# First slot's token list from expert 0's ranks, 16-bit lists, w2's first sum on ScalarE, early calls of GpSimd's functions

### What does this kernel compute?

```python
# attention: 2 x 8 heads, 768 positions, head size 64, window 128, 4 sinks
scores = where(is_sink | in_window, q @ k.T / 8, -1e9); attn = softmax(scores) @ v
# mixture: x [1536, 512], E = 8, w1 [8, 512, 1024], w2 [8, 1024, 512]
logits = x @ w_gate; noisy = logits + log1p(exp(x @ w_noise)) * noise
top2 = the two largest of noisy per token; g = softmax of the two
for e in range(E):
    h = maximum(x[mask_e] @ w1[e], 0)
    out[mask_e] += g[mask_e] * (h @ w2[e])
# dense: w_in [512, 2048], w_out [2048, 512]
h = out @ w_in; result = (h / (1 + exp(-h))) @ w_out
```

### What does the change do?

The rows of slot 0 all belong to expert 0, whose slots begin at 0, so the first list needs only expert 0's ranks: one comparison of 128 x 12 columns and 12 matmuls of one column, ahead of everything on the other experts. The full lists follow, from float16 operands with the token index innermost (the constants `row_c` and `slot_c` are built during attention and at the start), and their matmuls stand in the middle of slot 0's up product. The scale of expert 0's w2 comes from a sum of magnitudes on ScalarE in place of VectorE's maximum, and its top and powers are turned and spread by TensorE ahead of the first gather. All of w1's low half is done before the routing. GpSimd calls its maximum over partitions and an indirect DMA once ahead of their first use. TensorE gets 20 and 14 matmuls of 256 columns in front of the two first up products. `row_col` has two buffers.

```diff
 # constants and buffers
-        tok = sb("tok", [P, NT], F32)
+        row_c = sb("row_c", [P, P, 2 * NT], F16)
+        slot_c = sb("slot_c", [P, P // 4, 2 * NT], F16)
+        tok = sb("tok", [P, 2, NT], F16)
...
-        to_row = carve(NT * P).bitcast(F16).rearrange("p (n r) -> p n r", r=P)
+        to_row = carve(NT * P).bitcast(F16).rearrange("p (r n) -> p r n", n=2 * NT)
+        to_first = carve(NT * P // 2).bitcast(F16).rearrange("p (r n) -> p r n", n=NT)
 # GpSimd
-            pool.sem_inc(w_reduced[0], 1)
-            pool.sem_inc(w_reduced[1], 1)
+            pool.wait_ge(zeros_ready, 1)
+            for n in range(2):
+                pool.partition_all_reduce(w_absr[:, n:n + 1], y_pair[0][:, 0, n:n + 1], P, ABSMAX).then_inc(w_reduced[n], 1)
...
+            pool.indirect_dma_start(y_pair[0][:, 1, 0:E], None, noise,
+                                    bass.IndirectOffsetOnAxis(ap=part_i[:, 0:1].bitcast(U32), axis=0)).then_inc(warmed, 16)
+            pool.wait_ge(xs_stored, 16 * NT)
+            pool.wait_ge(warmed, 16)
+            pool.wait_ge(first_ready, 1)
+            pool.indirect_dma_start(rows[0], None, xs, bass.IndirectOffsetOnAxis(ap=first_token[:].bitcast(U32), axis=0))\
+                .then_inc(gathered[0], 16)
             pool.wait_ge(tokens_ready, 1)
-            pool.wait_ge(xs_stored, 16 * NT)
-            for s in range(3):
-                if s:
-
-                    pool.wait_ge(gathered[s - 1], 16)
+            for s in range(1, 3):
...
 # TensorE
-            pe.wait_ge(onehots_ready, 1)
-            for n in range(2 * NT):
-                last = pe.matmul(TOKEN_ps, to_row[:, n, :], to_slot[:, n, :], start=(n == 0), stop=(n == 2 * NT - 1))
-            last.then_inc(tokens_found, 1)
-            pe.wait_ge(routed, 1)
...
+            turn_tops(3).then_inc(top_turned, 1)
+            pe.wait_ge(first_rows_ready, 1)
+            for t in range(NT):
+                last = pe.matmul(FIRST_ps, to_first[:, :, t], tok[:, 0, t:t + 1], start=(t == 0), stop=(t == NT - 1))
+            last.then_inc(first_found, 1)
+            spread_powers(3).then_inc(powers_spread, 1)
+            for n in range(WARM_FIRST):
+                pe.matmul(S_ps[0][:, 0, 0:2 * P], warm[:, 0:P], warm, start=True, stop=True)
+
+            def find_tokens():
+                pe.wait_ge(onehots_ready, 1)
+                for n in range(2 * NT):
+                    last = pe.matmul(TOKEN_ps, to_row[:, :, n], to_slot[:, :, n], start=(n == 0), stop=(n == 2 * NT - 1))
+                last.then_inc(tokens_found, 1)
...
-                    up(0, 0, 0, h_done, h_lo_ready, True, {2: turn_second, 3: turn_w2_tops, 5: spread_w2_powers})
+                    up(0, 0, 0, h_done, h_lo_ready, True, {2: find_tokens})
...
             up_slot(0, 0, 0, True)
+            for n in range(WARM_SECOND):
+                pe.matmul(SO_ps[:, 1, 0:2 * P], warm[:, 0:P], warm, start=True, stop=True)
+            pe.wait_ge(gathered[1], 16)
+            turn_split(XT_ps[1], rows[1]).then_inc(turned, 1)
+            pe.wait_ge(slots_known, 1)
 # ScalarE
+            def sum_first(n):
+
+                act.wait_ge(first_in[1][n], 16)
+                part = parts(UN)[n]
+                act.activation(w2_first[:, part], stage[1][:, part], ACT.Abs, accum_out=w_part[:, 1, n:n + 1])\
+                    .then_inc(w2_summed, 1)
+
+            act.wait_ge(gated, NT)
+            for n in range(2):
+                sum_first(n)
             act.wait_ge(z_ready, 1)
...
+            for n in range(2, PARTS):
+                sum_first(n)
...
+            act.wait_ge(w_scaled[1], 1)
+            for n in range(PARTS - 1):
+                split_hi_part(1, 0, w2_first, n)
             copy_xT(0)
+            split_hi_part(1, 0, w2_first, PARTS - 1)
+            hidden(0, 0)
             copy_xT(1)
-            split_hi(1, 0, w2_first)
-            hidden(0, 0)
             turn_rows(2, 0)
+            act.wait_ge(routed, 1)
 # VectorE
+                if k == 6:
+                    small_steps.add(dve.tensor_single_scalar(row_c[:], iota_c[:].unsqueeze(2).to_broadcast([P, P, 2 * NT]), -1024.0,
+                                                             ALU.add))
...
-            split_lo(0, 0, 0, [0])
-            measure_first(1, 0)
-
+            split_lo(0, 0, 0, [0, 1])
...
-            split_lo(0, 0, 0, [1, 2])
+            split_lo(0, 0, 0, [2, 3])
...
+            dve.wait_ge(w2_summed, PARTS)
+            send_tops(3, w_part[:, 0, :], w_part[:, 1, :])
...
-            small_steps.add(dve.tensor_tensor(rank[:], RANK_ps, upto[:], ALU.add))
+            step(dve.tensor_tensor(rank[:], RANK_ps, upto[:], ALU.add))
+            step(dve.tensor_tensor(rank[:], rank[:], TOTAL_ps, ALU.subtract))
+            step(dve.scalar_tensor_tensor(first_row[:], member[:, 0, :], -1024.0, rank[:, 0, :], ALU.mult, ALU.add))
+            dve.tensor_tensor(to_first, row_c[:, :, 0:NT], first_row[:].unsqueeze(1).to_broadcast([P, P, NT]), ALU.is_equal)                .then_inc(first_rows_ready, 1)
+            dve.wait_ge(top_turned, 2)
+            powers_of_row()
+            dve.wait_ge(first_found, 1)
+            dve.tensor_copy(first_token[:], FIRST_ps).then_inc(first_ready, 1)
+            dve.wait_ge(powers_spread, 2)
+            scale_first(1)
+
...
-            step(dve.tensor_tensor(to_row, iota_c[:].unsqueeze(1).to_broadcast([P, N2, P]),
-                                   row_f[:].unsqueeze(2).to_broadcast([P, N2, P]), ALU.is_equal))
...
+            dve.tensor_tensor(to_row, row_c[:], row_f[:].unsqueeze(1).to_broadcast([P, P, N2]), ALU.is_equal)
+            small_steps.done()
+            dve.tensor_tensor(to_slot, to_slot, tok[:].rearrange("p k t -> p (k t)").unsqueeze(1).to_broadcast([P, COLS, N2]),
+                              ALU.mult).then_inc(onehots_ready, 1)
...
-            split_lo(0, 0, 0, [3])
...
-            for n in range(1, PARTS):
-                measure_first(1, n)
-            send_tops(3, w_part[:, 0, :], w_part[:, 1, :])
-            dve.wait_ge(top_turned, 2)
-            powers_of_row()
-            dve.wait_ge(powers_spread, 2)
-            scale_first(1)
             split_lo(1, 0, 0)
```

More of the change, by code:

```diff
@@ L201, in build @@
         row_i = sb("row_i", [P, 2 * NT], I32)
-        slot_f = sb("slot_f", [P, 2 * NT], F32)
-        row_f = sb("row_f", [P, 2 * NT], F32)
+        slot_f = sb("slot_f", [P, 2 * NT], F16)
+        row_f = sb("row_f", [P, 2 * NT], F16)
         used[0] = 0
         late_x = [carve(DM).bitcast(F16) for _ in range(3)]
-        to_row = carve(NT * P).bitcast(F16).rearrange("p (n r) -> p n r", r=P)
-        to_slot = carve(NT * COLS).bitcast(F16).rearrange("p (n s) -> p n s", s=COLS)
+        to_row = carve(NT * P).bitcast(F16).rearrange("p (r n) -> p r n", n=2 * NT)
+        to_slot = carve(NT * COLS).bitcast(F16).rearrange("p (s n) -> p s n", n=2 * NT)
+        to_first = carve(NT * P // 2).bitcast(F16).rearrange("p (r n) -> p r n", n=NT)
+        first_row = sb("first_row", [P, NT], F16)
+        first_token = sb("first_token", [P, 1], I32)
         slot_token = sb("slot_token", [P, COLS + 3], I32)
@@ L221, in build @@
         rows = [xT_g[n][:].rearrange("p c t -> p (c t)") for n in range(2)]
-        row_col = sb("row_col", [P, 1], I32)
+        row_col = [sb(f"row_col{n}", [P, 1], I32) for n in range(2)]
         xT = [sb(f"xT{n}", [P, 2 * DC, P], F16) for n in range(2)]
@@ L254, in build @@
         TOKEN_ps = SO_ps[:, 0, 256:256 + COLS]
+        FIRST_ps = SO_ps[:, 0, 300:301]
         H_ps = [S_ps[0], SO_ps]
@@ L283, in build @@
         member_ready, counted = sem("member_ready"), sem("counted")
+        w2_summed, slots_known, warmed = sem("w2_summed"), sem("slots_known"), sem("warmed")
+        first_rows_ready, first_found, first_ready = sem("first_rows_ready"), sem("first_found"), sem("first_ready")
         onehots_ready, tokens_found, tokens_ready = sem("onehots_ready"), sem("tokens_found"), sem("tokens_ready")
@@ L370, in build @@
         ALL = PAIRS * GROUPS
-        WARM, KEEP_WARM = 24, 64
+        WARM, KEEP_WARM, WARM_FIRST, WARM_SECOND = 24, 64, 20, 14
         W1_AT = [9, 11, 13, 16]
@@ L538, in _ @@
                     split_lo_x(t)
+            pool.indirect_dma_start(y_pair[0][:, 1, 0:E], None, noise,
[5 more added lines that the diff above has]
+                .then_inc(gathered[0], 16)
             pool.wait_ge(tokens_ready, 1)
-            pool.wait_ge(xs_stored, 16 * NT)
-            for s in range(3):
-                if s:
-                    pool.wait_ge(gathered[s - 1], 16)
+            for s in range(1, 3):
                 if s == 2:
                     pool.wait_ge(turned, 1)
-                pool.tensor_copy(row_col[:], slot_token[:, s:s + 1]).then_inc(col_ready, 1)
-                pool.wait_ge(col_ready, s + 1)
+                pool.tensor_copy(row_col[s % 2][:], slot_token[:, s:s + 1]).then_inc(col_ready, 1)
+                pool.wait_ge(col_ready, s)
```

(40 more changed lines are left out.)

### What does the profiler show before the change?

The page is one execution under the profiler, slowest core; times in us unless marked ns, Lnnn a source line. Parts: engine busy times, 40 slices in busy tenths (PEclk is TensorE's granted clock), DMA queues, the critical chain, the costliest instruction groups (busy, mean ns, idle before and its releaser), DMA issues.

```text
span 786.5 us, 21564 instructions
## 1 busy us (share of the span) xinstructions
PE 703.6 (89%) x7926; PEld 514.0 (65%) x7927; DVE 507.6 (65%) x913; ACT 308.0 (39%) x538; POOL 161.4 (21%) x218
## 2 busy tenths in 40 slices
PE   6899997705798989999999998698999999999998
PEld 5666665605556757777777776276777677777775
DVE  7767899994567776758484868565766562333332
ACT  3745678703233333324152435143353442222221
POOL 2556577211011011111011111042212000000000
PEclk9867798957989999999999999789999999999999
DMA  9923101604465574646565556537132210000001
GB/s 213 250 69 94 41 29 31 240 12 164 136 185 176 176 244 114 214 136 189 181 173 187 160 187 173 174 109 179 50 80 66 68 14 2 28 27 17 23 28 41
DMA packets 109279, 92.03 MB, mean 117 GB/s; under 512 B 82800, under 2 KB 82800, under 8 KB 109232
## 3 DMA queue, kind: packets, MB, share of 16 engines
q1 hardware_dynamic: 57776, 59.51, 24.2%
q10 hardware_dynamic: 47056, 17.46, 9.8%
q0 software_dynamic: 4400, 14.42, 6.7%
HBM read 65.95 MB, written 15.47 MB: 104 GB/s over the span
## 4 chain that ended last, share of the span: by engine, by line
PE 46%; DVE 23%; issue 8%; ACT 7%; DVEq 5%; DMA 4%; SPq 3%; POOL 2%; ACTq 1%; POOLq 0%
DVE w_abs L1359 6%; DVE w_ring L1394 4%; PE PT_ps L849 3%; PE PT_ps L851 3%; PE PT_ps L850 3%; PE S_ps L836 3%; PE O_ps L849 3%; PE S_ps L837 3%; PE SO_ps L836 3%; PE O_ps L850 3%; PE S_ps L838 3%; PE SO_ps L837 3%; PE O_ps L851 3%; PE SO_ps L838 3%; ACT w_ring L1011 3%
## 5 line engine op out<-in xcount | busy, mean ns | idle before, releaser
L836 PE MATMUL S_ps<-xT,w_ring 128*128 128x128 f16 x832 | 143.4, 221 | 6.5 <-DMA xT<-x_split 4.3
L837 PE MATMUL S_ps<-xT,w_ring 128*128 128x128 f16 x832 | 143.4, 221 | 0.0
L838 PE MATMUL S_ps<-xT,w_ring 128*128 128x128 f16 x832 | 143.4, 221 | 0.0
L836 PE MATMUL SO_ps<-xT,w_ring 128*128 128x128 f16 x832 | 140.7, 219 | 1.9 <-issue 1.6
L837 PE MATMUL SO_ps<-xT,w_ring 128*128 128x128 f16 x832 | 140.7, 219 | 0.0
L838 PE MATMUL SO_ps<-xT,w_ring 128*128 128x128 f16 x832 | 140.7, 219 | 0.0
L1011 ACT ACTIVATE w_ring<-stages,w_scale 128x1024 f32 (+1 forms) x80 | 85.6, 1137 | 114.4 <-DVE w_scale L1379 70.1
L1394 DVE SCALAR_TENSOR_TENSOR w_ring<-stages,w_scale,w_ring 128x1024 f32 (+1 forms) x80 | 97.7, 1279 | 5.7 <-issue 2.9
L1359 DVE TENSOR_REDUCE w_abs<-stages 128x1 f32<-128x4096 f32 x18 | 79.5, 4419 | 21.1 <-issue 21.1
L849 PE MATMUL PT_ps<-w_ring,h_hi 128*128 128x512 f16 x208 | 79.8, 384 | 10.5 <-DVE h_lo L1582 10.5
L836 PEld LDWEIGHTS S_ps<-xT,w_ring 128*128 128x128 f16 x832 | 82.3, 99 | 10.5 <-issue 6.8
(11 more groups left out here) (304 smaller groups left out, 1233.7 us busy)
## 6 DMA issues: line engine op xcount, KB each, us to landing
stages<-in_moe_w SPq DMA_DIRECT2D x14, 2048.0 KB, 8.8
y_sorted<-y_sb ACTq DMA_DIRECT2D x28, 256.0 KB, 2.3
stages<-in_moe_w SPq DMA_DIRECT2D x8, 512.0 KB, 3.7
stages<-in_moe_w_in SPq DMA_DIRECT2D x2, 2048.0 KB, 9.0
stages<-in_moe_w_out SPq DMA_DIRECT2D x2, 2048.0 KB, 8.9
x2T<-in_q SPq DMA_DIRECT2D x16, 192.0 KB, 3.4
x2T<-in_k SPq DMA_DIRECT2D x16, 192.0 KB, 3.8
stages<-in_v SPq DMA_DIRECT2D x16, 192.0 KB, 3.9
```

The lines of the kernel that those rows point to most:

```text
L836: pe.matmul(h, w_hi_c, xT[parity][:, c, :], start=(c == 0), stop=False)
L837: pe.matmul(h, w_hi_c, xT[parity][:, DC + c, :], start=False, stop=False)
L838: last = pe.matmul(h, w1_v2[:, ring, 1, c, f * P:(f + 1) * P], xT[parity][:, c, :], start=False, stop=(c == DC - 1))
```

### What were the times without the change?

| | |
|---|---|
| runs before | 784.94, 778.15, 784.94 us; median 784.94 |
| profiled execution | 788.22 us, span 786.5 us, mean granted clock 0.934 |
| busy PE, DVE, ACT, POOL | 703.6, 507.6, 308.0, 161.4 us |
| attention, up to the last gate product | 0 to about 155 us |
| routing, until the first up product | about 155 to 184.8 us |
| slots of the experts, then the dense layer | from 184.8 us on |

### Did it help?

Faster: a run takes 1.4% less time than it did.

| | before | after |
|---|---|---|
| runs, us | 784.94, 778.15, 784.94, 787.11, 798.56 | 777.11, 770.48, 771.40, 782.66, 767.66 |
| median, us | 784.94 | 771.40 |
| ratio to before | | 0.9855, 95% interval 0.9809 to 0.9901 |
| profiled execution, span, granted clock | 788.22, 786.5, 0.934 | 777.11, 775.3, 0.934 |

The kernel became 1.45% faster. The medians are over all five runs; the ratio and its interval leave out one slow run of each kernel (798.56 and 782.66 us), so the ratio stands for 11.4 us (8 to 15) where the medians differ by 13.5. Of the page after, these are the span, the engines' busy time, and the slices of TensorE, VectorE and the granted clock.

What follows compares the result with a forecast made beforehand. It took TensorE to be held until slot 1's down product could start, behind VectorE's h_lo. That came 11 plus 5 to 6 us earlier; less 1 to 2 us for `row_c`, net 16 us: 769 us, range 760 to 778.

Steps and rivals of the forecast that it cites:

- The first gather no longer waits for the full lists: Slot 0's first gather, issued at 174.86 us before, was to be issued at about 167.5 us, behind a short list.
- The gather shrinks because the next w1's load no longer falls on it: First gather: 7.47 us was to become 3.4 to 4 us, as the 2 MB load comes earlier.
- The second slot: Slot 1: tokens near 177, gather until 182, up product at 184 to 185 us, some 7 us earlier than before.
- VectorE's row without the measuring: VectorE no longer measures w2 (3.5 us) nor waits for its scale; w2's split_lo ends near 186 rather than 197.3 us.
- the first reduction over partitions loses its 4.98 us of issue: The first maximum over partitions was to start right behind its releaser, as a normal one does, saving 4.98 us.
- Slot 1's h_lo 16 to 18 us earlier: VectorE's h_lo for slot 1: 11 us plus 5 to 6 us earlier, near 201 instead of about 218.4 us.
- The constant `row_c` costs 1 to 2 us inside attention: Some 3 us of added VectorE work inside attention, of which the forecast gave back 1 to 2 us.
- The net of 16 us: Whole kernel: the gain left after `row_c`'s cost, with later waits staying, giving 769 us.

### Why was the prediction right in its time and its mechanism, and wrong in one step?

The forecast was 769 us with a range of 760 to 778; measured were 771.40 us, from 784.94. The change works by letting VectorE finish the low half of slot 1's hidden layer (its h_lo) earlier, for which TensorE waited 7.4 us before: counted from `member`, the first result of the routing, it ended at 56.3 us before and at 42.4 us after, and TensorE's wait fell to 3.6 us.

**The main cause.** Two rows of work met in front of that point. One was VectorE's: it measured w2 for 3.5 us behind the routing, then waited 7.7 us until TensorE, held by the gathers, had turned the tops of w2 (its largest magnitudes, for the scale):

```profile
177.65 3.47 DVE L1316 TENSOR_REDUCE w_part<-stages 128x1 f32<-128x1024 f32 x3
...
189.03 0.28 DVE L1280 TENSOR_REDUCE top_row<-O_ps 2x1 f32<-2x128 f32 x1 [7.66 <-PE O_ps L688]
```

The other was slot 0's own: full lists, a gather of 7.47 us, a product that began at half clock. The change shortens both, and one alone gives little. With w2's scale put back behind the product the kernel took 780.67 us (0.9989 of before), though slot 0's product began as early as in the changed kernel; 4 of the 11.6 us that slot 1's h_lo lost there come from that run's own order on ScalarE. With w2's scale moved alone it took 780.54 us (0.9966, interval up to 1.0003), held by slot 0's late product: slot 1's h_lo came 3.0 us earlier than before. The change with everything but the short list gave 773.88 us. So taking the early scale out costs the most (9.3 us between the medians, against 2.5 for the short list), but how much belongs to each part by itself can't be said, as each needs the other. The warming matmuls and the 16-bit lists were not run alone.

**The first gather no longer waits for the full lists.** Forecast: issue 5.4 us behind `member`, first up product 10.9 us behind it; measured 4.8 and 10.1 us. Right. Without the short list the product began 8.3 us later and slot 1's h_lo ended 6.0 us later, in part because the product then ran at half clock for its first 4 us; the kernel took 773.88 us.

**The gather shrinks because the next w1's load no longer falls on it.** Right: 3.42 us. With only w1's last low quarter moved in the kernel before, 7.47 became 3.62 us; with GpSimd's early calls removed it stayed at 3.64 us, so it was the 2 MB load and not a slow first call.

**The second slot.** Forecast: its up product at 184 to 185 us, 22 to 23 us behind `member`. Measured 20.8 us, against 32.3 us before, so 11.5 us earlier. The forecast called this some 7 us, where its own times lie 9 to 10 us ahead of the 194.33 us at which that product began before. The slip did not enter its sum, which went by VectorE.

**VectorE's row without the measuring.** The forecast had the low half of w2 done 24 us behind `member` and slot 0's h_lo right behind it; measured 21.7 us, 2.3 us better than said.

**The step that failed: "the first reduction over partitions loses its 4.98 us of issue".** It didn't: 5.08 us after. GpSimd's early call of that function at 4.4 us had no effect on the reduction at 200 us, and with both of its early calls removed the kernel took 770.11 us. The wait follows MODIFY_POOL_CONFIG, an instruction that the trace shows ahead of such calls: at 194.7 us, the reduction at 200.55 us. With one more call right behind the gathers the same wait (175.8 to 181.8 us) fell where nobody waited; the next reduction began 0.2 us after its releaser, slot 1's h_lo ended at 37.0 us and the kernel took 757.91 us (0.968 of before, 0.9632 to 0.9728). So the change left 5.4 us at this point unused. From `member` to the end the traces differ by 7.9 us; why the medians differ by 13.5 us stays open.

**Slot 1's h_lo 16 to 18 us earlier.** Measured 13.9 us: the sum lost 5 us by the failed step and got 1 to 3 us back; the low half of w2, done 2.3 us sooner than said, is the part of it that the trace shows. One error covered a part of the other.

**The constant `row_c` costs 1 to 2 us inside attention.** Its instruction took 2.32 us, not 3. The trace after has `member` 5 us later, and that goes with the granted clock: from 20 to 145 us it was 0.76 there and 0.82 before. With 0.88 and 0.89 kernels that hold the same `row_c` reached `member` at 155.68, 158.22 and 159.16 us, and with 0.86 those without it at 156.84 and 159.36 us. A cost of 1 us can't be excluded.

**The net of 16 us.** The medians differ by 13.5 us; the ratio stands for 11.4 us, with an interval of 8 to 15. So the size was 2 to 5 us too high, about what the failed step was to bring. From `member` to the end the traces differ by 16.2 us, but that this meets the forecast is chance: 2.3 us of it lie behind slot 1's h_lo, where the execution traced of the kernel before took 568.1 us and those of all seven other kernels 563.3 to 565.8 us, among them two that hold a single step of the change.

### What carries over to other kernels?

Before shortening one wait, list all that the next common point waits for: here a late gather and a late scale of w2 each hid the other, and one fix alone was worth half a per cent or less (both intervals reach 1), the whole set 1.45%. A warming call can be lost when much stands between it and the call that matters: here the one at 4.4 us brought nothing, the one at 175.8 us, in the last idle stretch, did. Whether it worked is seen from the later call: it must start right behind its releaser. Where the granted clock moves the stage before the change by several us, compare traces from a common event behind it.

### What did the runs show of the hardware?

- GpSimd's maximum over partitions ran 5.9 us behind the MODIFY_POOL_CONFIG at 194.7 us and 6.0 us behind that at 175.8 us. The Trainium skill, "GPSIMD Engine Reference", section "2.1 Instruction dispatch", says that the first call to a freshly loaded function waits about 6 us, measured there as 5.95 us from this instruction to the call, less the wait for an event, with no instruction in the profile to show for it. These two agree, and so do the first calls of the two kernels without an early one: 203.6 to 209.47 us in the kernel before, 189.1 to 194.89 us in the changed kernel without early calls. The pair at 4.3 us doesn't: its call followed 0.1 us later. Nor do the loop's later pairs, as that at 221.4 us with its reduction at 221.47 us. Whether something between 4.8 and 194.7 us took the function away again, or its place in the program decides, was not tried.
- A comparison of float16 operands with unit steps took 1.75 us for 3072 columns, where the float32 one took 3.28 us in the chain before. The type and the order of the axes were changed together, so these runs don't tell them apart. The Trainium skill, "VectorE: DVE Perf Modes", section "What auto-detection actually checks", has a two-tensor operation run in a doubled mode when all operands are 16 bits wide with steps of one; the factor here, 1.9, agrees, with one operand broadcast along the outer dimension.
- The granted clock fell in the midst of attention, at different times and for different lengths: before it was 0.66 from 40 to 60 and 0.71 from 60 to 80 us, after it was 0.67, 0.68 and 0.66 in the three stretches of 20 us from 80 to 140 us. Over the eight profiled executions `member` lay up to 11 us apart.
- Behind 20 matmuls of 256 columns that ended as the gather landed, the next product ran at a granted clock of 1.00; in the kernel without the short list they ended 9.4 us before the gather landed, and the product ran at 0.50 for its first 4 us.
